# Layer 2's weight chunks: one per block over four tiles instead of three, their low parts on GpSimd

## The diff under test

The chunks are spread differently: one in each of the units 0, 1, 3, 4, 6, 7, 9, 10 and 12 to 15 of tiles 1 to 4 (`CALM`), 12 to a tile, until 43 are done. Before, units 12 to 15 of tiles 1 and 2 had two each, and tile 4 none. There are three buffers for chunks instead of five, and they lie behind the place of three tiles' results instead of two, so `copy_out` waits for the parks one tile later. After parking chunk k, SyncE loads chunk k + 2 instead of k + 3. `chunk_lo` moves from VectorE to GpSimd, where it stands behind `prepare` and `rest` of the block two ahead, and ahead of the sums for later chunks. `prepare` does r and k in two instructions of half the size.

```diff
@@ -64,7 +64,8 @@
 WIDE = 2 * DM
 SUMMED = 4 * TRIPLES + 1
 CHUNKS = 5 * TRIPLES + 2 + NF
-BUFFERS = 5
+CALM = QUIET + (12, 13, 14, 15)
+BUFFERS = 3
 RING = 6
 UNITS += [[(f, 0, TT) for f in range(NF)] for _ in range(TILES - 1)]
 BASE = [sum(len(u) for u in UNITS[:t]) for t in range(TILES + 1)]
@@ -222,10 +223,10 @@
         h_raw = [xs_raw[:, i // KD, KD + i % KD, :] for i in range(6)] + [g_lo_raw[:, 1]]
         g_high = [g_hi[:, 0], g_hi[:, 1], g_lo[:, 0]]
 
-        PARK = 2 * KD * TT
-        result = [mid[:, PARK + n * WIDE:PARK + (n + 1) * WIDE] for n in (2, 3, 4, 0, 1)]
-        raw_group = mid[:, PARK + BUFFERS * WIDE:PARK + BUFFERS * WIDE + 3 * DM]
-        made = [mid[:, PARK + BUFFERS * WIDE + (3 + n) * DM:PARK + BUFFERS * WIDE + (4 + n) * DM] for n in range(3)]
+        PARK = 3 * KD * TT
+        raw_group = mid[:, PARK:PARK + 3 * DM]
+        made = [mid[:, PARK + (3 + n) * DM:PARK + (4 + n) * DM] for n in range(3)]
+        result = [mid[:, PARK + 6 * DM + n * WIDE:PARK + 6 * DM + (n + 1) * WIDE] for n in range(BUFFERS)]
         park = nc.dram_tensor("park", (CHUNKS, P, WIDE), F32, kind="Internal").ap()
 
         def bank(name):
@@ -433,15 +434,10 @@
 
         def chunks_at(t, s):
 
-            if not 1 <= t <= 3:
+            if not 1 <= t <= 4 or s not in CALM:
                 return ()
-            base = (t - 1) * NF
-            if s in QUIET:
-                return (base + QUIET.index(s),)
-            if s >= 12:
-                first = base + len(QUIET)
-                return (first + s - 12,) if t == 3 and s < NF - 1 else () if t == 3 else (first + 2 * (s - 12), first + 2 * (s - 12) + 1)
-            return ()
+            k = (t - 1) * len(CALM) + CALM.index(s)
+            return (k,) if k < CHUNKS else ()
 
         def chunks_after(n):
 
@@ -451,8 +447,8 @@
 
         def sum_index(k):
 
-            late, place = divmod(k, NF)
-            if place < len(QUIET) and (late < 2 or place < SUMMED - 2 * len(QUIET)):
+            late, place = divmod(k, len(CALM))
+            if late < 3 and place < len(QUIET) and late * len(QUIET) + place < SUMMED:
                 return late * len(QUIET) + place
             return None
 
@@ -473,7 +469,7 @@
 
         def result_of(k):
 
-            return k % BUFFERS if k < 2 * NF else k % 3
+            return k % BUFFERS
 
         def uses(k):
 
@@ -672,8 +668,8 @@
                 for k in chunks_after(n):
                     sp.wait_ge(park_lo, k + 1)
                     sp.dma_start(park[row_of(k)], result[result_of(k)]).then_inc(parked[result_of(k)], 16)
-                    if k + 3 < CHUNKS and sum_index(k + 3) is None:
-                        load_chunk(k + 3)
+                    if k + 2 < CHUNKS and sum_index(k + 2) is None:
+                        load_chunk(k + 2)
 
             def load_single():
 
@@ -738,7 +734,7 @@
                 move_x(n)
                 if n + 2 < NT * B and n % B == B - 1:
                     load_rest(n + 2)
-                if n >= B + 3 and n < 5 * B:
+                if n >= B + 3 and n < 6 * B:
                     park_chunks(n)
                 if n in (B + 2, B + 3, B + 5, B + 7, B + 9, B + 11):
                     load_raw((n - B - 1) // 2)
@@ -842,10 +838,11 @@
             def prepare(n):
 
                 a, b = divmod(n, B)
-                rows = buffers(n).rk.rearrange("p a h (c t) -> p (a h) c t", c=2)
-                twice = decay.rearrange("p a (h o) t -> p (a h) o t", o=1)[:, :, :, SUB // 2:SUB // 2 + SUB]
                 pool.wait_ge(rk_in[b], a * 32 + 32)
-                pool.tensor_tensor(rows, rows, twice.broadcast_to([PR_ROWS, 2 * HP, 2, SUB]), ALU.mult).then_inc(r_dec, 1)
+                for i in range(2):
+                    rows = buffers(n).rk[:, i].rearrange("p h (c t) -> p h c t", c=2)
+                    twice = decay[:, i].rearrange("p (h o) t -> p h o t", o=1)[:, :, :, SUB // 2:SUB // 2 + SUB]
+                    pool.tensor_tensor(rows, rows, twice.broadcast_to([PR_ROWS, HP, 2, SUB]), ALU.mult).then_inc(r_dec, 1)
 
             def rest(n):
 
@@ -984,10 +981,18 @@
                 combine(made_at(i, 1), raw_w(0, 2), made_at(i, 0), ALU.subtract, n + 1)
                 combine(made_at(i, 2), made_at(i, 0), raw_w(0, 0), ALU.add)
 
+            def chunk_lo(k):
+
+                pool.wait_ge(park_hi, k + 1)
+                to = result[result_of(k)]
+                pool.tensor_tensor(to[:, DM:WIDE].bitcast(F32R), chunk_source(k), to[:, 0:DM], ALU.subtract).then_inc(park_lo, 1)
+
             pool.wait_ge(ds_done, B)
             for n in range(2 * B, NT * B):
                 prepare(n)
                 rest(n)
+                for k in chunks_after(n - 2):
+                    chunk_lo(k)
                 j, later = divmod(n - 2 * B, 2)
                 if j < TRIPLES and later == 0:
                     first_chunk(4 * j)
@@ -997,6 +1002,9 @@
                     fourth_chunk(4 * j + 3)
                 elif j == TRIPLES and later == 0:
                     single_chunk(4 * j)
+            for n in range(NT * B - 2, NT * B):
+                for k in chunks_after(n):
+                    chunk_lo(k)
 
             def x_sum_of(p, i, a, b, op, after=0):
 
@@ -1128,9 +1136,11 @@
 
                 act.wait_ge(win_ready, NF)
                 act.wait_ge(wout_ready, NF - 2)
-                if t >= 2:
+                if t >= 3:
+                    act.wait_ge(park_lo, chunk_of_sum(SUMMED - 1) + 1)
+                if t >= 4:
                     for r in range(BUFFERS):
-                        act.wait_ge(parked[r], 16 * len([k for k in range(2 * NF if t == 2 else CHUNKS) if result_of(k) == r]))
+                        act.wait_ge(parked[r], 16 * len([k for k in range(CHUNKS) if result_of(k) == r]))
                 for kd in BY_ACT:
                     if kd < KD - 1:
                         act.wait_ge(acc_done, t * (KD - 1) + kd + 1)
@@ -1364,12 +1374,6 @@
                 dve.wait_ge(rk_in[n], 32)
                 dve.tensor_tensor(first[n].rk, first[n].rk, decay, ALU.mult).then_inc(r_first, 1)
 
-            def chunk_lo(k):
-
-                dve.wait_ge(park_hi, k + 1)
-                to = result[result_of(k)]
-                dve.tensor_tensor(to[:, DM:WIDE].bitcast(F32R), chunk_source(k), to[:, 0:DM], ALU.subtract).then_inc(park_lo, 1)
-
             def decay_k(n):
 
                 if n < EARLY:
@@ -1498,9 +1502,11 @@
 
                 dve.wait_ge(win_ready, NF)
                 dve.wait_ge(wout_ready, NF - 2)
-                if t >= 2:
+                if t >= 3:
+                    dve.wait_ge(park_lo, chunk_of_sum(SUMMED - 1) + 1)
+                if t >= 4:
                     for r in range(BUFFERS):
-                        dve.wait_ge(parked[r], 16 * len([k for k in range(2 * NF if t == 2 else CHUNKS) if result_of(k) == r]))
+                        dve.wait_ge(parked[r], 16 * len([k for k in range(CHUNKS) if result_of(k) == r]))
                 for kd in range(KD):
                     if kd not in BY_ACT or t == TILES - 1:
                         if kd < KD - 1:
@@ -1540,8 +1546,6 @@
                         decay_k(3)
                     if t == 0 and s in (3, 7):
                         decay_k(s // 7)
-                    for k in chunks_at(t, s):
-                        chunk_lo(k)
                 if not last:
                     copy_out(t)
 
@@ -1657,7 +1661,7 @@
                 if n < B:
                     pe.wait_ge(r_first, n + 1 + min(n + 1, EARLY) + n // 3)
                 else:
-                    pe.wait_ge(r_dec, n - B + 1)
+                    pe.wait_ge(r_dec, 2 * (n - B + 1))
                 if n >= EARLY:
                     pe.wait_ge(sel_done, 2 * n)
                 if n > EARLY:
@@ -1719,7 +1723,7 @@
                 pe.wait_ge(xlo_done, n)
                 before_part(n, 1).then_inc(turned_done, 1)
                 if ahead:
-                    pe.wait_ge(r_dec, n - B + 2)
+                    pe.wait_ge(r_dec, 2 * (n - B + 2))
                     update_halves(n + 1, False)
                 pe.wait_ge(turned_done, n - B + 1)
                 if ahead:
```

## The program it belongs to

```python
def _attn_ref(r, k, v, w, u):              # r, k, v: 4 x 8 x 768 x 48; w, u: 8 x 48
    for t in range(S):
        cur = np.einsum('bhd,bhe->bhde', u[None] * kt, vt)
        y[:, :, t] = np.einsum('bhd,bhde->bhe', rt, state + cur)
        state = w[None, :, :, None] * state + np.einsum('bhd,bhe->bhde', kt, vt)

def _moe_ref(x, w_in, w_out):              # 3072 x 384 -> 2048 -> 384
    h = x @ w_in
    return (h * (1.0 / (1.0 + np.exp(-1.702 * h)))) @ w_out

def _moe2_ref(x, w_in, w_out):             # the same sizes
    h = x @ w_in
    sp = np.where(h > 20.0, h, np.log1p(np.exp(np.minimum(h, 20.0))))
    return (h * np.tanh(sp)) @ w_out

def reference(**kwargs):
    x = attn_out.transpose(0, 2, 1, 3).reshape(B * S, H * D)
    return _moe2_ref(_moe_ref(x, ...), ...)
```

## The kernel as it stood

| | before |
|---|---|
| time, median of 3 runs (lowest to highest) | 853.35 us (849.2 to 853.79) |
| profiled execution: time, span in the profile | 854.89 us, 853.1 us |
| mean granted TensorE clock | 0.993 of full speed |
| TensorE busy | 832.1 us (98%) |
| VectorE busy | 396.5 us (46%) |
| ScalarE busy | 369.9 us (43%) |
| GpSimd busy | 299.5 us (35%) |
| chunks parked, first and last start | 118.0 us, 341.7 us |

### One profiled run, no edit

One profiled execution on the slowest core, in us unless ns is written; L12 is line 12 of the kernel. 1 busy time (PEld: TensorE's weight loads), 2 busy tenths in 40 slices (PEclk: granted clock), 3 DMA queues, 4 the chain that ended last, 5 costly groups with the idle time before them and its releaser, 6 DMA issues.

```text
span 853.1 us, 16160 instructions
## 1 busy us (share of the span) xinstructions
PE 832.1 (98%) x6355; PEld 690.8 (81%) x6355; DVE 396.5 (46%) x639; ACT 369.9 (43%) x677; POOL 299.5 (35%) x293
## 2 busy tenths in 40 slices
PE   8999999999998997999999999999999999999998
PEld 7988887878886886888888888888788888888886
DVE  7755355645653554143111254444544455444445
ACT  4643333344334332223353354456445466345543
POOL 6879617534453332131573040017700036200000
PEclk9999999999999999899999999999999999999999
DMA  9555334665656463241033223344554443444401
GB/s 265 179 193 132 105 103 150 186 231 176 180 155 231 129 180 113 76 121 30 20 111 123 99 78 130 145 148 149 186 185 148 148 143 117 139 178 146 149 19 74
DMA packets 65740, 118.76 MB, mean 139 GB/s; under 512 B 8161, under 2 KB 38242, under 8 KB 65666
## 3 DMA queue, kind: packets, MB, share of 16 engines
q1 hardware_dynamic: 65136, 117.54, 42.9%
q10 hardware_dynamic: 530, 0.20, 0.1%
HBM read 88.02 MB, written 21.63 MB: 129 GB/s over the span
## 4 chain that ended last, share of the span: by engine, by line
PE 85%; SPq 5%; DMA 4%; DVE 2%; issue 2%; POOL 1%; ACT 1%; ACTq 0%; DVEq 0%; POOLq 0%
PE h L1895 19%; PE h L1820 19%; PE acc L1848 18%; PE acc L1970 11%; PE pair L1970 7%; SPq L632 4%; PE a_bank L1970 4%; DMA park<-mid 3%; DMA mid<-in_wts 1%; PE pair L1737 1%; PE pair L1708 1%; PE a_bank L1651 1%; SPq L610 1%; PE a_bank L1750 0%; DVE g_lo L1495 0%
## 5 line engine op out<-in xcount | busy, mean ns | idle before, releaser
L1820 PE MATMUL h<-xs,win_hi 128*128 128x512 f32 (+1 forms) x636 | 176.2, 379 | 9.6 <-DMA xs<-xt 4.1
L1495 DVE TENSOR_TENSOR g_lo<-h,g_hi 128x512 fp32r<-128x512 f32 (+1 forms) x106 | 67.7, 641 | 212.0 <-ACT g_hi L1125 212.0
L1556 DVE TENSOR_TENSOR xs_raw<-xs_raw,h 128x512 f32<-128x512 f32 x120 | 79.8, 686 | 134.0 <-PE h L1895 132.3
L1820 PEld LDWEIGHTS h<-xs,win_hi 128*128 128x128 f32 x636 | 113.8, 190 | 32.3 <-issue 11.2
L1125 ACT ACTIVATE g_hi<-h 128x512 fp32r<-128x512 f32 (+1 forms) x106 | 59.4, 560 | 120.5 <-PE acc L1848 119.4
L1121 ACT ACTIVATE h<-h 128x512 f32<-128x512 f32 (+1 forms) x106 | 57.7, 544 | 110.2 <-PE h L1820 107.4
L848 POOL TENSOR_TENSOR arena<-arena 112x1024 f32<-112x1024 f32 x20 | 48.3, 2414 | 123.8 <-DMA arena<-in_rk 118.1
L1848 PE MATMUL acc<-g_hi,wout_hi 128*128 128x512 f32 (+1 forms) x318 | 85.8, 372 | 3.2 <-ACT mid L1139 2.6
L1848 PE MATMUL acc<-g_lo,wout_hi 128*128 128x512 f32 (+1 forms) x318 | 85.5, 371 | 0.0
L1848 PE MATMUL acc<-g_hi,wout_lo 128*128 128x512 f32 (+1 forms) x318 | 85.4, 371 | 0.0
L1820 PE MATMUL h<-xs,win_lo 128*128 128x512 f32 (+1 forms) x318 | 84.0, 372 | 0.0
(11 more groups left out here) (215 smaller groups left out, 1428.4 us busy)
## 6 DMA issues: line engine op xcount, KB each, us to landing
win_lo<-park SPq DMA_DIRECT2D x48, 384.0 KB, 3.5
park<-mid SPq DMA_DIRECT2D x43, 384.0 KB, 3.0
win_hi<-park SPq DMA_DIRECT2D x8, 1152.0 KB, 5.4
arena<-in_rk SPq DMA_DIRECT2D x46, 192.0 KB, 3.6
wout_hi<-park SPq DMA_DIRECT2D x7, 1152.0 KB, 5.4
mid<-in_wts SPq DMA_DIRECT2D x16, 384.0 KB, 6.8
win_hi<-park SPq DMA_DIRECT2D x8, 768.0 KB, 6.9
xs<-xt SPq DMA_DIRECT2D x117, 48.0 KB, 2.0
```

Of the source, the lines that this page charges most:

```text
L1495: dve.tensor_tensor(g_lo[:, g % 2, cols], h_cols(g), f32(g_hi[:, g % 2, cols]), ALU.subtract).then_inc(glo_done, 1)
L1556: dve.tensor_tensor(to, to, bank, op).then_inc(read, 1)
L1820: ins = pe.matmul(hb, w[:, f, kd, :], x_part(lo, par, kd)[:, c0:c1], start=i + kd == 0, stop=i == 2 and kd == KD - 1)
```

## Timing with the edit

Run time went up by 0.69%.

The changed kernel took 859.03 us (median; 857.02 to 860.74), the kernel before 853.35 us: a ratio of 1.0069, with a 95% interval of 1.0048 to 1.0090. It is slower by 5.7 us. The profiled execution took 857.16 us with a span of 855.4 us, near the lower end of its runs, and that of the kernel before (854.89 us) lies above all the runs that gave its median, so the two spans lie only 2.3 us apart.

What follows compares the result with a forecast made beforehand. The prediction took TensorE, busy 98% of the span, as the bound, so only its waits and clock count. It put 24 us added less 12 us removed, 12 us net, and predicted 865 us, range 850 to 877.

Steps and rivals of the forecast that it cites:

- TensorE is the bound: Whole span: TensorE is busy 98% of it, so only its waits and its clock can move the time.
- the wait for late moves and the wait of the copy for parks: Tile 3 moves (4.1 us), tile 2 copy (2.6 us): both waits go; 12 us removed in the sum.
- a chain through `rest`, low part, park, load and gate: Ends of tiles 1, 2, 3: unit 14's load lands late, holding the next tile's first gate; 5 us each.
- these three ends would cost 18 us of waits: Ends of tiles 1 to 3: 5 us each, plus 2 to 3 us more delay in tiles 1 and 2.
- GpSimd's sums behind the low parts: Tiles 1 and 2: sums stand behind low parts, delaying SyncE's next loads by 2 to 3 us more.
- the low clock behind each wait: TensorE after each tile-end wait: a low granted clock costs some 2 us each, making 24 us with the waits.
- The route to the other side: Tile ends: load lands before TensorE drains, stalls below 2 us, 845 us; faster by over 0.5% given 0.13.

## Looking back

### Why the prediction was right, and where it was off

Some words first. A weight chunk of layer 2 is split into a high part (ScalarE) and a low part (now GpSimd); when both are there, SyncE parks the chunk in device memory and loads a later one into the buffers. `rest` is GpSimd's work on the operands of the attention block two ahead, and a burst is the attention of one block.

The main cause of the 5.7 us is the place of the low parts in GpSimd's program order. With the low parts of units 12 and 13 moved ahead of `rest` and nothing else touched, the changed kernel took 840.47 us instead of 859.03 us. The order alone costs 18.6 us, and the rest of the change gives about 14 us back (840.47 against 854.56 us of the kernel before in the same runs; beside the changed kernel that one took 853.35 us). No run separates the parts of that gain (the spread, the buffers, the later copy).

- **That TensorE is the bound, and that only its waits and its clock can move the time: held.** Its busy time is 832 us in both profiles. VectorE lost 42.6 us of work; with its low parts given back to it, and all else as changed, the kernel was no slower (837.23 us) than with them on GpSimd ahead of `rest` (840.47 us).
- **That the change removes the wait for late moves and the wait of the copy for parks, about 12 us with the low clock behind them: held.** The profile before had 4.1 and 2.6 us of them, and 1.8 us of small waits for `g_lo` (the low part of a gate's result) in tiles 1 and 2; after, the copy waits no more and the moves cost 1.6 us. With the low clock behind them (about 1.7 and 3.2 us) that is 13.4 us before. The kernel with only the order mended is 14 us faster than the kernel before, which is of the same size.
- **That a chain through `rest`, low part, park, load and gate would stop TensorE at the ends of tiles 1, 2 and 3: held, link by link.** GpSimd waited 5.39 us for the operands of `rest` at the end of tile 1, ScalarE then 10.66 us for the load, TensorE 4.09 us for the gate. Two cuts at different links, the low parts ahead of `rest` and the operands of `rest` ahead of the moves, both took the three waits away (840.47 and 844.71 us).
- **That these three ends would cost 18 us of waits: too much, and the largest part of what put the forecast at 865 us instead of 859 us.** They cost 4.1, 4.3 and 4.0 us, 12.3 us in all, and 1.6 us for moves. The prediction ran the chain from the end of `rest` at 260.7 to TensorE's start near 270, 9.3 us, with 4 us for the load. Measured from the end of `rest` to TensorE's next product it took 6.7 us in tile 1 (183.7 to 190.5) and 6.8 us in tiles 2 and 3 (265.4 to 272.2, 345.1 to 351.9). The load came 2.8 us after its issue in all three (185.10 to 187.89, 266.73 to 269.58, 346.47 to 349.30), not in the 4.2 us that the trace before had at the same place. There it was issued right behind the three operand loads of `rest` (192 KB each) and a park:

```profile
252.33 0.59 SPq L613 DMA_DIRECT2D arena<-in_k  x1
252.96 0.43 SPq L616 DMA_DIRECT2D arena<-in_v  x1
253.43 0.43 SPq L619 DMA_DIRECT2D arena<-in_r  x1
253.91 0.43 SPq L674 DMA_DIRECT2D park<-mid  x1
254.38 0.43 SPq L668 DMA_DIRECT2D mid<-in_wts  x1
```

In the changed kernel these operands had landed 4.5 us before, at 180.6, and only a park (184.72) went just ahead of the load. The other kernels bear this out: with the low parts ahead of `rest` the load goes right behind the three operand loads again and took 4.4 us (177.79 to 182.17); with the operands loaded ahead of the moves it goes behind a park alone and took 2.8 us (181.96 to 184.77). So a landing time was taken from a place where three other transfers stood right in front and used for one where they did not. No run changes that alone.

- **That GpSimd's sums behind the low parts would delay SyncE by 2 to 3 us more in tiles 1 and 2, on top of 5 us at each end: a delay came, but little of it is shown to be the sums'.** At the ends of tiles 1 and 2 SyncE issued the loads of r and k 3.6 us after ScalarE took the burst's result (168.01 against 164.40, 250.60 against 247.03), where before it issued them at the same time (168.29 and 243.93). At the end of tile 3, where no sums stand, it was 2.5 us (329.86 against 327.40), 1.1 us less. So `rest` ended 19.3, 18.3 and 17.7 us after the burst instead of the forecast 17. The waits stayed near 4 us all the same, because the chain behind `rest` was 2.5 us shorter than forecast. That each wait came so near to the 5 us is in part luck: the two errors ran against each other.
- **That the low clock behind each wait costs 2 us: held.** 0.91 over 20 us is 1.8 us, three times.

Added up over the whole of the two profiles, TensorE's waits are 18.6 us after and 16.5 us before, and the low clock behind them costs 5.4 us after and 4.9 us before: 2.6 us more, against 2.3 us between the two spans. The medians lie 5.7 us apart; the other 3.4 us are in neither trace, since the profiled execution of the kernel before (854.89 us) lies above all the runs that gave its median, and that of the changed kernel (857.16 us) at the lower end of its runs. The route to the other side, a load that lands before TensorE has drained the tile, did not happen in the changed kernel; both kernels that let the load out earlier show what it is worth (840.47 and 844.71 us).

### What to carry to other kernels

Before an instruction is moved to an engine with time to spare, read what stands ahead of it in that engine's program order and what that waits for: GpSimd was 35% busy, but the moved work inherited the wait for a DMA that had nothing to do with it. Place it in the gap in front of such a wait, not behind it; here that move of a few lines was worth 18.6 us and turned a slower kernel into a faster one. When a duration is taken from a trace to price a chain, check what stands in front of that transfer there, and whether the change leaves it so: the same 192 KB took 4.2 us behind three other loads and 2.8 us without them.

### What the runs showed of the hardware

The same subtraction of 128 x 384 has very different prices. On GpSimd it took 1.01 us on the mean. On VectorE, in the kernel before, it took 0.55 us at 253.31, with GpSimd idle, but its mean was 1.02 us. Of the two that took 2.14 us together from 249.23, the first took 1.67 us, beside GpSimd's decay of 2.42 us from 248.08, and the second, when the decay was over, 0.54 us:

```profile
248.08 2.42 POOL L848 TENSOR_TENSOR arena<-arena 112x1024 f32<-112x1024 f32 x1 [2.54 <-DMA arena<-in_rk]
...
249.23 2.14 DVE L1371 TENSOR_TENSOR mid<-mid 128x384 fp32r<-128x384 f32 x2
...
253.31 0.55 DVE L1371 TENSOR_TENSOR mid<-mid 128x384 fp32r<-128x384 f32 x1
```

The first did not run slowly beside the decay; it ended 0.4 us after it (250.91 against 250.49). So did every one of the 20 of VectorE's 43 subtractions that took more than 0.6 us: each ended 0.41 to 0.42 us after a GpSimd instruction that it overlapped, up to 3.25 us after its own start (318.42 to 321.67, GpSimd's instruction until 321.25). At 0.55 us each the 43 would have taken 24 us; the other 20 of the 43.6 us that VectorE spent on them were time beside GpSimd. With the low parts on VectorE and the chunks spread, the mean fell to 0.78 us. The Trainium skill, GPSIMD Engine Reference, section Engine selection, puts GpSimd at about half of VectorE's speed for elementwise work on two inputs, and its Key points say that the two share their interfaces to the memory, with contention where VectorE reads two inputs from it; the trace agrees with both (1.01 against 0.55 us, and 1.67 us beside the decay).

A stop of TensorE of 4.0 to 4.3 us was followed by a clock of half speed for a few products, and the price fell on the work behind the stop. After 4.09 us of waiting at the end of tile 1 TensorE started again at 190.46; from 192 to 194 us the granted clock was 0.50, the lower of its two levels (1.2 instead of 2.4 GHz), and from 195 us 1.00 again. Groups of three products started 0.78, 1.21 and 1.28 us apart there, where they are 0.68 us apart elsewhere. The Trainium skill, TensorE: Matmul & The Clock Gate, says in Part 1, on the clock gate, that the slow state is the default and that activity releases it; the trace agrees in that the clock rose again while TensorE worked, and in the kernel whose waits had gone it was 1.000 over the span.
